# The order of one queue's transfers and the place of a sum in an attention pipeline

## The edit

SP's queue gets another order in each pair's turn: the transfer of the second head's first half comes ahead of the load of k and q of head 1, that load comes behind the transfer of the second half, and the load of the second MLP's weights (`load_ln`) moves from the turn's end to its middle. After the last turn the four first loads of the gelu MLP's weights are issued behind the first transfer, without the transfers between them. `x_sum` moves from steps 7 and 10 to steps 8 and 10, and within its step from behind the second `turned_low` to ahead of `inverse`; `x_high` goes from steps 8 and 11 to 9 and 11, and the first `x_low` from step 8 to step 9.

```diff
-        X_SUM_STEPS, X_STEPS = (7, 10), (8, 11)
+        X_SUM_STEPS, X_STEPS = (8, 10), (9, 11)
...
             def place_turn(it, last=False, first=False):
-                load_kq(it, 1)
                 if not first:
                     move_second(it - 2, 0)
                 place_head(it, 0)
                 if not first:
                     move_second(it - 2, 1)
+                load_kq(it, 1)
                 load_v(it, 0)
                 if not last:
                     load_kq(it + 1, 0)
+                load_ln(it)
                 move_first(it - 1, 0)
                 place_head(it, 1)
                 move_first(it - 1, 1)
                 load_v(it, 1)
-                load_ln(it)
...
-            load_gelu(0, 0)
             move_second(ITS - 2, 0)
-            load_gelu(0, 1)
+            for r in range(RAW):
+                load_gelu(0, r)
             move_second(ITS - 2, 1)
-            load_gelu(0, 2)
             move_first(ITS - 1, 0)
             move_first(ITS - 1, 1)
-            load_gelu(0, 3)
             move_second(ITS - 1, 0)
             move_second(ITS - 1, 1)
...
                         turned_low(*lagged(it, n, TURN_LAG, STEPS), 0)
+                    if n in X_SUM_STEPS and exists(it, n, STEPS, STEPS):
+                        x_sum(it - 1, X_SUM_STEPS.index(n))
                     if pair:
                         inverse(*lagged(it, n, 2, STEPS))
                     if turns:
                         turned_low(*lagged(it, n, TURN_LAG, STEPS), 1)
                     if drain and n in GATE_STEPS:
                         gated(0, GATE_STEPS.index(n))
-                    if n in X_SUM_STEPS and exists(it, n, STEPS, STEPS):
-                        x_sum(it - 1, X_SUM_STEPS.index(n))
...
-            X_SPLIT_STEPS = [QT + 2, QT + 5]
+            X_SPLIT_STEPS = [QT + 3, QT + 5]
```

## The computation

```python
mask = q_assign[:, :, :, None] == k_assign[:, :, None, :]
scores = scale * np.matmul(q, k.transpose(0, 1, 3, 2))
scores = np.where(mask, scores, -1000000000.0)
scores = scores - np.max(scores, axis=-1, keepdims=True)
attn = np.exp(scores)
attn = attn / (np.sum(attn, axis=-1, keepdims=True) + 1e-09)
x = np.matmul(attn, v)              # then heads side by side: 1536 x 512
...
h = x @ w_in                        # 512 x 2048
x = (h * (1.0 / (1.0 + np.exp(-1.702 * h)))) @ w_out
...
h = x @ w_in2                       # 512 x 1024, softmax gate, layer norm
out = ln @ w_out2
```

## The kernel as it stood

| what | before |
|---|---|
| time, median of 3 runs (lowest to highest) | 649.68 us (648.47 to 651.68) |
| the profiled execution's own time, its span | 648.44 us, 646.6 us |
| PE (TensorE) busy | 625.0 us, 97% |
| DVE (VectorE) busy | 457.2 us, 71% |
| ACT (ScalarE) busy | 345.9 us, 53% |
| POOL (GpSimd) busy | 444.0 us, 69% |
| chain that ended last: PE, POOL, issue, DVE, DMA | 61%, 13%, 9%, 7%, 5% |

### Profiler output for the unedited kernel

One profiled execution on the slowest core, in us unless ns is written; L12 is line 12 of the kernel. 1 busy time (PEld: TensorE's weight loads), 2 busy tenths in 40 slices (PEclk: granted clock), 3 DMA queues, 4 the chain that ended last, 5 costly groups with the idle time before them and its releaser, 6 DMA issues.

```text
span 646.6 us, 11261 instructions
## 1 busy us (share of the span) xinstructions
PE 625.0 (97%) x3269; PEld 533.3 (82%) x3269; DVE 457.2 (71%) x780; ACT 345.9 (53%) x698; POOL 444.0 (69%) x475
## 2 busy tenths in 40 slices
PE   7899999999999997999999999999999999999998
PEld 4589899899998886888878888788888888888876
DVE  4899999989989864446446776844556588778660
ACT  3889889889888862333334443353332144443341
POOL 3898979889897675566666767766666776867000
PEclk9999999999999998999999999999999999999999
DMA  8856475564664613233332323222331000000001
GB/s 352 283 134 176 119 186 148 139 172 119 187 162 98 195 46 89 99 97 98 97 97 86 104 82 95 95 93 96 97 98 32 1 0 18 33 17 17 33 32 50
DMA packets 26889, 67.47 MB, mean 104 GB/s; under 512 B 4464, under 2 KB 9584, under 8 KB 26864
## 3 DMA queue, kind: packets, MB, share of 16 engines
q1 hardware_dynamic: 25136, 64.02, 33.6%
q10 hardware_dynamic: 1728, 3.15, 1.3%
HBM read 46.51 MB, written 4.72 MB: 79 GB/s over the span
## 4 chain that ended last, share of the span: by engine, by line
PE 61%; POOL 13%; issue 9%; DVE 7%; DMA 5%; SPq 2%; ACT 1%; POOLq 0%; DVEq 0%; ACTq 0%
PE banks L651 7%; PE banks L652 6%; PE banks L653 6%; PE banks L666 6%; PE banks L667 6%; PE banks L668 6%; DMA xh<-second_head 3%; PE banks L621 3%; PE banks L636 3%; POOL probs L1509 3%; PE banks L789 2%; PE banks L787 2%; PE banks L788 2%; DVE neg_max L1113 2%; PE banks L758 2%
## 5 line engine op out<-in xcount | busy, mean ns | idle before, releaser
L1133 DVE TENSOR_TENSOR probs_tl<-banks,probs_th 128x384 fp32r<-128x384 f32 x192 | 100.5, 547 | 11.9 <-ACT probs_th L906 10.3
L1509 POOL TENSOR_SCALAR probs<-probs,row_inv 128x768 f32<-128x768 f32 x96 | 87.6, 914 | 24.5 <-DVE row_inv L1127 23.8
L895 ACT ACTIVATE probs<-banks,neg_max 128x768 f32<-128x768 f32 x96 | 87.9, 915 | 9.0 <-DVE neg_max L1113 8.8
L1113 DVE TENSOR_REDUCE neg_max<-banks 128x1 f32<-128x768 f32 x96 | 90.9, 948 | 0.2 <-PE banks L608 0.2
L906 ACT CAST probs_th<-banks 128x384 fp32r<-128x384 f32 x192 | 82.9, 486 | 11.9 <-PE banks L621 10.8
L621 PE MATMUL banks<-ident,probs 128*128 128x128 f32 x576 | 81.8, 274 | 6.8 <-DVE probs_tl L1133 5.2
L1107 DVE TENSOR_TENSOR gl<-gate,gh 128x512 fp32r<-128x512 f32 x48 | 40.3, 840 | 62.6 <-ACT gh L880 62.6
L1487 POOL TENSOR_SCALAR downh<-gelu_raw 128x512 fp32r<-128x512 f32 x48 | 31.8, 662 | 72.1 <-PE banks L668 72.1
L621 PEld LDWEIGHTS banks<-ident,probs 128*128 128x128 f32 x576 | 68.1, 140 | 14.6 <-DVE probs_tl L1133 9.0
L651 PE MATMUL banks<-xh,uph 128*128 (+1 forms) x192 | 75.8, 395 | 4.2 <-POOL upl L1479 4.2
L1489 POOL TENSOR_TENSOR downl<-gelu_raw,downh 128x512 fp32r<-128x512 f32 x48 | 76.2, 1587 | 4.0
(11 more groups left out here) (166 smaller groups left out, 1396.6 us busy)
## 6 DMA issues: line engine op xcount, KB each, us to landing
gelu_raw<-w_gelu SPq DMA_DIRECT2D x48, 512.0 KB, 3.5
pair_t<-lots SPq DMA_DIRECT2D x8, 768.0 KB, 9.8
ln_raw<-w_ln SPq DMA_DIRECT2D x8, 512.0 KB, 4.1
v_raw<-v_r SPq DMA_DIRECT2D x16, 192.0 KB, 2.6
out<-gelu_raw ACTq DMA_DIRECT2D x12, 256.0 KB, 2.0
kq_raw<-k_t SPq DMA_DIRECT2D x14, 192.0 KB, 3.3
kq_raw<-q_t SPq DMA_DIRECT2D x14, 192.0 KB, 3.5
q_parts<-k_high SPq DMA_DIRECT2D x14, 192.0 KB, 2.5
```

The lines of the kernel that those rows point to most:

```text
L895: nc.scalar.activation(probs[:, n % NP, :].rearrange("p (c t) -> p c t", c=2), score_banks(it, n), ACT.Exp, bias=neg_max[:, n % NP:n % NP ...
L1113: nc.vector.tensor_reduce(out=neg_max[:, col], in_=score_banks(it, n), op=ALU.max, axis=mybir.AxisListType.XY, negate=True).then_inc(max_d ...
L1133: nc.vector.tensor_tensor(probs_tl[half % 2][at], pt_bank(n, c).rearrange("p (t s) -> p t s", t=CH), probs_th[half % 2][at].bitcast(F32), ...
L1509: nc.gpsimd.tensor_scalar(tile, tile, row_inv[:, n % NP:n % NP + 1], 1.0, ALU.mult, ALU.mult).then_inc(norm_done, 1)
```

## Timing with the edit

Run time went up by 0.56%.

The changed kernel takes 653.39 us (median of 6 runs, 652.87 to 654.68), the kernel before in the same runs 649.91 us (648.47 to 651.68). The ratio is 1.0056, with a 95% interval of 1.0038 to 1.0074: slower by about 3.5 us, and outside the forecast range. The profiled execution's span is 651.9 us against 646.6.

The account below looks back on a forecast made before the run. TensorE was taken to set attention's pace, about 26 us a pair of heads. Seven VectorE waits removed would give 4 to 8 us; taking 4.5, with the MLPs unchanged, it predicted 645.2 us, range 641.5 to 649.5.

Parts of the forecast that it names:

- a wait of about 1 us is possible, and GpSimd has 2.9 us free a turn: Attention turns: head 1's q and k land some 3 us later, near 175, while GpSimd scales them at 174.69.
- its case on the other side: Late q and k hold GpSimd 2 us a turn, past its slack, giving about 655 us; slower had chance 0.13.
- The 8.1 us of waits in front of the sum should go: Attention, 63 to 256 us: VectorE's seven waits for the second head's transfer vanish through earlier transfers and a later first sum.
- The gain: Seven waits, each worth 0.56 us (TensorE's idle time) to 1.16 us (VectorE's), give 4 to 8 us; 4.5 taken.
- TensorE comes close to setting the pace of a turn: Attention turn: TensorE, busy 25.54 of 26.10 us, sets the pace; VectorE's stalls reach it only in part.
- the gelu weights' loads did hold up the first transfer after the last turn: After the last turn: the gelu weights no longer delay the first transfer, one of the seven waits.
- a sum ahead of the inverse costs little: Step 10's sum delays an inverse by 0.6 to 1.2 us, but GpSimd's product of it is turned four steps later.

## Afterwards

### Why the prediction was wrong

The forecast was 645.2 us, 4.5 us faster; measured was 653.39, 3.5 us slower.

**The main cause is one line: the load of head 1's q and k, moved behind the placing of head 0 in SP's order.** Moved so alone in the kernel before, it costs 8.2 us (658.25 us, 1.33% slower, interval 0.86 to 1.79%). Put ahead again in the changed kernel, the time falls from 653.39 to 646.71 us, 0.41% under the kernel before. SP issues in order, and the placing of head 0 waits for GpSimd's low part of that head's key and for its move. So the load of the next key came to wait for GpSimd's work on this one, and GpSimd for the load: a ring of 27.83 us (low part done at 118.52 us; move, waits and issues until 124.64; load until 128.23; GpSimd then busy for 17.85 of 17.93 us until the next low part at 146.35). It reaches TensorE as 5.2 us of waits in six turns for the mask rows of that late key. A turn of the kernel before, from one first sum of x to the next, takes 26.49 us. The changed kernel's turns, at a mean of 27.57 us, are the ring's.

The load's buffer was no reason for it to be late. In the changed kernel GpSimd's last reading of one load ended at 134.82 us, and the next load into the same place was issued at 151.81:

```profile
133.82 1.00 POOL L1441 TENSOR_TENSOR k_low<-kq_raw,k_high 128x384 fp32r<-128x384 f32 x1
...
151.81 0.54 SPq L376 DMA_DIRECT2D kq_raw<-k_t  x1
```

The Trainium skill, page "DMA: Bandwidth & Descriptors", section "Anatomy of one DMA — SWDGE (gpsimd) path", says, beside GpSimd's own transfers but of the DMA engines in general, that they do not wait on semaphores, and that the wait sits with the issuing sequencer, before dispatch. The trace agrees: 17 us lie between the buffer's last use and the issue, and SP stood for 9.2 of them at waits for other tiles, 5.6 for parts of q and k that GpSimd makes.

**The step that failed: "a wait of about 1 us is possible, and GpSimd has 2.9 us free a turn".** The size of the wait came out, 6.4 us in six turns or 1.07 us each, but by luck: with the load as late and the sums put back to their old steps, the same wait was 16.6 us at nearly the same turn (27.80 us against 27.57). That slack absorbs it was wrong. Free time in a turn can absorb a delay that comes from outside. This wait came from GpSimd's own work of the same turn, so it added to the ring, and the free time only grew with it: GpSimd was idle for 2.9 us in the turn that the forecast looked at and for 27.85 - 22.89 = 4.96 us in the turn of that ring (3.2 and 4.7 us as means of four turns). The forecast had the late load as its case on the other side, through the products and the next pair's keys, with about 655 us. That is the right load, the way that the ring closes and near the right time; but it asked for a hold of 2 us a turn, past GpSimd's slack, where 1.07 us within it were enough. Slower got a chance of 0.13 because the two numbers, 1 us of wait and 2.9 us of slack, were set against each other without asking what the load waits for.

**"The 8.1 us of waits in front of the sum should go" was wrong as well.** In the changed kernel 6.8 us of them are left, in front of the second sum of a turn. The forecast compared the first transfer's new time with the first sum's new step. The second transfer still stands behind the placing of head 0, and the second sum was moved ahead of the inverse, so that VectorE comes to it earlier in its step: with the load put ahead, the waits are 8.3 us with the sums ahead of the inverse and 0.4 us with them behind it. That the second sum was free of waits before because VectorE had already lost its time at the first is likely, but not shown.

**The gain was over-sized.** The sum took 0.56 us of TensorE's idle time a turn as its least and VectorE's 1.16 us as its most. With the load put ahead and the sums behind the inverse, the waits fell from 8.1 to 0.4 us, and a turn only from 26.49 to 26.15 us: 0.34 us, less than the least. Over six turns that is 2 us, and roughly so: two kernels whose turns have the same program differed by 0.18 us in this measure, and one turn of the kernel before took only 26.14 us although it held a wait of 0.91 us. The kernel is then 2.0 to 4.0 us faster than before (647.40 us), of which the new order of the last transfers gives 0.1 to 2.0 when it is made alone. As means of four turns TensorE was idle for 0.53 us before and still for 0.35 with the waits gone: the idle time that the forecast took as its least gain hung on VectorE's waits only in part. The Trainium skill, page "Perfetto Trace Analysis", section "Optimization Strategy", advises to look for the gaps on the engine that one optimizes for and for what blocks it there. The forecast took the gaps of VectorE, which was not that engine, as its most: with 7.7 of those 8.1 us gone, and the last transfers reordered too, the kernel gained 2.0 to 4.0 us.

**What held.** TensorE comes close to setting the pace of a turn where no ring is longer (25.80 of 26.15 us busy with the waits gone), and the gelu weights' loads did hold up the first transfer after the last turn: with their order changed alone, the wait of 1.46 us in front of the last turn's first sum is gone. That a sum ahead of the inverse costs little is shown only with the load ahead: 646.71 us with it ahead, 647.40 with it behind, no difference that the runs can tell.

**What stays open.** The late load costs 8.2 us alone, and the whole change, which has it, 3.5. With the late load and all but the sums of the change, the kernel takes 655.87 us. That is 2.4 us less than with the late load alone; there the first sum of the last turn waits 2.38 us for its transfer, here not at all. The sums then give back about 2.5 us more, while alone they cost 1.7 us. In the profiled executions 1.0 us of that lies in the turn before 64 us (from one low part of head 0's key to the next, 24.96 us against 23.95) and 1.0 us in the five turns behind it (139.19 against 138.14 us); why was not followed. The move of the second MLP's weights within the turn was not tried alone.

### What to carry to other kernels

On a queue that issues in order, moving a load behind another transfer also moves it behind every wait that this transfer has. Before doing so, follow those waits back: if they lead to the engine that the load feeds, the load can close a ring, and its length (the transfers, the issues and the engine's work between them) is then the least turn (here 27.83 us), whatever free time that engine shows. And a wait on an engine that does not set the pace is worth what the pace-setter idles for it: here waits of 1.16 us a turn stood against 0.5 us of TensorE's idle time, and the turn gave about 0.3. The way to size such a wait is the pace-setter's turn, not the sum of the waits.

### What the runs showed of the hardware

The same sum on VectorE (two inputs of 128x384 fp32 in SBUF) took 0.56 us when GpSimd stood idle and 1.14 us when GpSimd worked beside it. With the load put ahead, all sums ahead of the inverse took 0.55 to 0.56 us, and those behind it 1.14 us at the median. The timelines of the kernel with the load ahead, once with the sum ahead of the inverse and once behind it, show both (start, duration, instruction, idle time before it):

```profile
123.15 0.56 DVE L1137 TENSOR_TENSOR x_sums<-x_sums,xh  x1 [1.33 <-DMA xh<-second_head]
...
123.99 0.91 POOL L1507 TENSOR_SCALAR probs<-probs,row_inv 128x768 f32<-128x768 f32 x1 [2.43 <-DVE row_inv L1125]
```

```profile
116.62 1.14 DVE L1137 TENSOR_TENSOR x_sums<-x_sums,xh  x1
...
116.45 0.91 POOL L1507 TENSOR_SCALAR probs<-probs,row_inv 128x768 f32<-128x768 f32 x1 [1.02 <-DVE row_inv L1125]
117.33 0.81 POOL L1451 TENSOR_SCALAR v_parts<-v_raw 128x384 fp32r<-128x384 f32 x1
```

In the first, GpSimd waits for the inverse that stands behind the sum, so it is idle while the sum runs; in the second it works all through the sum. In the kernel before, the first sum waited in six turns and took 0.56 us in four of them, while the second sum behind it took 1.13 to 1.16 us, so a first sum that no longer waits can pay 0.58 us back. Whether this is why the waits that went were worth less than their length is not shown. The Trainium skill, page "GPSIMD Engine Reference", section "8. Key points", says that GpSimd shares its SBUF interfaces with VectorE, with contention for VectorE instructions that have two SBUF inputs; the trace agrees, at 0.56 against 1.14 us.
